# Attention in front of two mixtures of experts: a batch's first two query tiles without separate sinks, values read in place

**Trace summary.** One profiled execution on the slowest core, in us unless ns is written; L12 is line 12 of the kernel. 1 busy time (PEld: TensorE's weight loads), 2 busy tenths in 40 slices (PEclk: granted clock), 3 DMA queues, 4 the chain that ended last, 5 costly groups with the idle time before them and its releaser, 6 DMA issues.

```text
span 1385.8 us, 21528 instructions
## 1 busy us (share of the span) xinstructions
PE 1358.2 (98%) x7415; PEld 1208.2 (87%) x7416; DVE 702.8 (51%) x1310; ACT 450.7 (33%) x871; POOL 423.1 (31%) x595
## 2 busy tenths in 40 slices
PE   8999989999999999999999999999999999999997
PEld 7999678888887899988889999888899999888896
DVE  8886572242645544544444554544444554444453
ACT  6887441241433431322222231312222232212221
POOL 3111021112403550514334160514324160523431
PEclk9999999999999999999999999999999999999999
DMA  6450362130301111110111011110111111110111
GB/s 125 102 113 32 131 224 95 45 121 31 122 0 31 31 31 46 47 31 31 30 30 30 30 30 45 45 30 30 30 30 30 33 33 43 42 31 30 30 45 45
DMA packets 96879, 73.34 MB, mean 53 GB/s; under 512 B 45472, under 2 KB 78272, under 8 KB 96832
## 3 DMA queue, kind: packets, MB, share of 16 engines
q1 hardware_dynamic: 92560, 62.20, 14.9%
q0 software_dynamic: 3904, 10.52, 2.2%
q10 hardware_dynamic: 368, 0.02, 0.0%
HBM read 62.48 MB, written 10.23 MB: 52 GB/s over the span
## 4 chain that ended last, share of the span: by engine, by line
PE 70%; DVE 1%; POOL 1%; issue 0%; ACT 0%; POOLq 0%; DVEq 0%; ACTq 0%
PE ps L2141 37%; PE ps L2116 32%; PE ps L2061 0%; POOL w_lo L738 0%; PE ps L2047 0%; DVE h_lo L1577 0%; ACT w_hi L977 0%; DVE mix L1552 0%; DVE t_u L1589 0%; POOLq L58 0%; PE ps L2070 0%; DVE t_c L1603 0%; POOL out_dram L807 0%; DVE t_u L1608 0%; DVE row_sum L1541 0%
## 5 line engine op out<-in xcount | busy, mean ns | idle before, releaser
L2116 PE MATMUL ps<-x_hi,w_hi 128*128 128x384 f32 x896 | 301.2, 336 | 2.9 <-DVE t_u L1589 1.6
L1619 DVE SCALAR_TENSOR_TENSOR acc<-ps,mix,acc 128x512 f32<-128x512 f32 x180 | 135.0, 751 | 329.3 <-PE ps L2141 329.2
L2141 PE MATMUL ps<-w_hi,h_hi 128*128 128x512 f32 x768 | 300.2, 391 | 0.0
L2116 PE MATMUL ps<-x_hi,w_lo 128*128 128x384 f32 x896 | 299.9, 335 | 0.0
L2116 PE MATMUL ps<-x_lo,w_hi 128*128 128x384 f32 x896 | 299.8, 335 | 0.0
L2141 PE MATMUL ps<-w_hi,h_lo 128*128 128x512 f32 x768 | 299.7, 390 | 0.0
L2141 PE MATMUL ps<-w_lo,h_hi 128*128 128x512 f32 x768 | 299.6, 390 | 0.0
L738 POOL TENSOR_TENSOR w_lo<-w_raw,w_hi 128x256 fp32r<-128x256 f32 x224 | 157.3, 739 | 87.2 <-ACT w_hi L977 87.2
L2116 PEld LDWEIGHTS ps<-x_hi,w_hi 128*128 128x128 f32 x896 | 168.2, 188 | 6.1 <-DVE t_u L1589 2.5
L2141 PEld LDWEIGHTS ps<-w_hi,h_hi 128*128 128x128 f32 x768 | 144.2, 188 | 33.1 <-DVE h_lo L1577 5.3
L2141 PEld LDWEIGHTS ps<-w_hi,h_lo 128*128 128x128 f32 x768 | 144.2, 188 | 30.5
(11 more groups left out here) (306 smaller groups left out, 1742.5 us busy)
## 6 DMA issues: line engine op xcount, KB each, us to landing
w_raw<-in_moe_w_dram SPq DMA_DIRECT2D x64, 256.0 KB, 2.9
w_raw<-in_moe_w_dram SPq DMA_DIRECT2D x16, 1024.0 KB
first_raw<-in_moe_w_dram SPq DMA_DIRECT2D x4, 1024.0 KB, 8.4
stage_a<-in_moe_w_dram SPq DMA_DIRECT2D x4, 1024.0 KB, 5.4
stage_b<-in_moe_w_dram SPq DMA_DIRECT2D x4, 1024.0 KB, 7.4
y_rows_dram<-y_blk POOLq DMA_DIRECT2D x14, 256.0 KB
q_raw<-in_q_dram SPq DMA_DIRECT2D x12, 256.0 KB, 3.3
k_raw<-in_k_dram SPq DMA_DIRECT2D x12, 256.0 KB, 4.2
```

The lines of the kernel that those rows point to most:

```text
L1619: dve.scalar_tensor_tensor(out=acc[:, m, :], in0=ps[:, 4 + t % 3, :], scalar=mix_flat[:, bass.ds(e + m * (E + 1), 1)], in1=acc[:, m, :], o ...
L2116: last = pe.matmul(ps[:, bank, 0:CT], w_part[:, j, w, ks], x_part[:, x, k, cols], start=(opens and k == 0 and h == 0), stop=(k == 1 and h ...
L2141: last = pe.matmul(ps[:, 4 + t % 3, :], h_part[j][:, a, t // 3, ts], w_part[:, 2 * j + a, :], start=(j == 0 and a == 0 and n == 0), stop=( ...
```

**Old kernel.**

- time, median of 3: 1387.85 us (1385.99 to 1389.59)
- profiled execution, its span: 1385.8 us
- TensorE busy over the span: 1358.2 us (98%)
- VectorE, ScalarE, GpSimd busy over the span: 702.8, 450.7, 423.1 us
- from 10 to 20 us: TensorE, VectorE, ScalarE busy: 9.29, 9.25, 6.68 us
- from 20 to 30 us: the same: 8.75, 9.15, 8.08 us
- from 30 to 40 us: the same: 9.20, 7.91, 8.79 us
- from 150 to 200 us (after attention): the same: 42.75, 37.19, 17.68 us

**Computes.**

```python
B, H, S, D = 2, 8, 768, 64
keep = (pos[None, :] < n_sink) | ((rel >= 0) & (rel < window))   # n_sink 4, window 128
scores = np.where(keep, scale * (q @ k.T), -1e9)
a = np.exp(scores - scores.max(-1)); a = a / (a.sum(-1) + 1e-9)
x = a @ v                       # all heads side by side: 1536 x 512
x = moe(x)                      # 8 experts, one per token, hidden size 1024
out = moe2(x)                   # 8 experts, all of them for every token
```

**Modification.** In the first two query tiles of each batch (8 of the 24 steps) the sinks are no longer separate columns: they are keys of tile 0, which is one of the key tiles at hand, and the mask lets them through there. Those steps have no sink scores, no sink masking, no packing, no sink transpose, no sink product. The first tile of a batch works on one key tile in place of two: 128 columns of scores, one transpose and one product per head. In all 24 steps the product with the values reads v_all, where the values were loaded, and the copy to v_use is gone. The setup of the sinks' keys moves behind the first two maskings. Key tile t of a step is then the tile of its parity, as the keys already were.

```diff
+        def with_sinks(s):
+            return s >= 0 and (s // 2) % JT >= 2
+        def columns(s):
+            j = (s // 2) % JT
+            return PART if j == 0 else WIN if j == 1 else CW
+        def key_tiles(s):
+            return 1 if (s // 2) % JT == 0 else 2
...
-                    hold(2 + t)
-                    pool.tensor_tensor(v_use[:, t, :], v_all_flat[:, bass.ds(lin(i, 2 * DM, t * DM), DM)], ones_row,
-                                       ALU.mult).then_inc(v_ready, 1)
...
-                    last = act.activation(pr[:, c % 2, l, :], sc[:, c % 2, l, :], ACT.Exp,
+                    last = act.activation(pr[:, c % 2, l, 0:n], sc[:, c % 2, l, 0:n], ACT.Exp,
...
-                act.activation(pT[:, c % 2, :], banks(4, 2), ACT.Copy).then_inc(pT_ready, 1)
+                n = key_tiles(4 * i + c) * PART
+                act.activation(pT[:, c % 2, :].rearrange("p (l n) -> p l n", l=HH)[:, :, 0:n],
+                               banks(4, 2).rearrange("p (l n) -> p l n", l=HH)[:, :, 0:n], ACT.Copy).then_inc(pT_ready, 1)
...
-                                              in1=okay[:, par, :], op0=ALU.is_ge, op1=ALU.mult))
+                                              in1=okay[:, par, :], op0=ALU.is_lt, op1=ALU.max))
...
-                dve.tensor_reduce(maxs[:, par, :], sc[:, par, :, :], AX.X, ALU.max).then_inc(max_done, 1)
+                dve.tensor_reduce(maxs[:, par, :], sc[:, par, :, 0:columns(4 * i + c)], AX.X, ALU.max) \
+                   .then_inc(max_done, 1)
...
+                if with_sinks(s):
+                    if sinks_to(s) == 1:
+                        pe.wait_ge(sinks_ready, 2)
...
+                    for a in range(2):
+                        sink_out = ps[:, 6, 0:4 * SINKS].rearrange("p (h q s) -> p h q s", h=2, q=2)[:, :, a, :]
+                        last = pe.matmul(sink_out, qT[:, par, a, :],
+                                         k_sink[:, (2 * i + c // 2) // JT, 2 * half + a, :], start=True, stop=True)
...
                 for l in range(HH):
-                    for t in range(2):
+                    for t in range(key_tiles(s)):
 
                         o = head_of(half, l) * D
+                        of = m if t == m % 2 else m - 1
                         last = pe.matmul(ps[:, 7, l * D:(l + 1) * D],
                                          pT[:, par, (2 * l + t) * PART:(2 * l + t + 1) * PART],
-                                         v_use[:, t, o:o + D], start=False, stop=(l == HH - 1 and t == 1),
-                                         skip_group_check=True)
+                                         v_all[:, of, o:o + D], start=(not sinks and t == 0),
+                                         stop=(l == HH - 1 and t == key_tiles(s) - 1), skip_group_check=True)
```

More of the change, by code:

```diff
@@ L168, in attention_moe_moe @@
         v_all = take("v_all", [PART, TILES, DM])
-        v_use = take("v_use", [PART, 2, DM])
         qT = take("qT", [PART, 2, 2, PART])
@@ L299, in attention_moe_moe @@
         sinks_zeroed = sem("sinks_zeroed")
-        v_ready = sem("v_ready")
         before_filled = sem("before_filled")
@@ L441, in tile_of, with sinks_to @@
             return (u % 2) * (TILES // 2) + t
+        def with_sinks(s):
+            return s >= 0 and (s // 2) % JT >= 2
+        def sinks_to(s):
+            return sum(with_sinks(x) for x in range(s + 1))
+        def columns(s):
[3 more added lines that the diff above has]
+            return 1 if (s // 2) % JT == 0 else 2
         def head_of(half, l):
@@ L609, in _ @@
             pool.iota(sink_iota[:, :, :], [[0, HH], [1, SINKS]], base=0, channel_multiplier=0, **imprecise)
-            pool.memset(v_use[:, 1, :], 0.0)
             pool.memset(ones[:, :], 1.0).then_inc(consts_ready, 1)
@@ L644, in _ @@
                 pool.dma_start(y_rows_dram[N + c:N + c + 1, :], zero[0:1, :]).then_inc(y_buffer_free[c], 16)
[L646 to L658, removed]
-                for t in range(2):
[L660 to L663, removed]
-                    hold(2 + t)
-                    pool.tensor_tensor(v_use[:, t, :], v_all_flat[:, bass.ds(lin(i, 2 * DM, t * DM), DM)], ones_row,
-                                       ALU.mult).then_inc(v_ready, 1)
[L667 to L673, removed]
+            for s in range(STEPS):
+                if with_sinks(s):
+                    pool.wait_ge(exp_done, s + 1)
+                    pool.tensor_tensor(sinkp[:, s % 2, :].rearrange("p (l s) -> p l s", l=HH),
+                                       pr[:, s % 2, :, WIN:CW],
+                                       ones[:, 0:HH * SINKS].rearrange("p (l s) -> p l s", l=HH), ALU.mult) \
+                        .then_inc(sinks_packed, 1)
             pool.wait_ge(flag_ready, 1)
@@ L842, in exps @@
                     act.wait_ge(p_transposed, lin(i, 4, c - 1))
+                n = columns(4 * i + c)
                 for l in range(HH):
-                    last = act.activation(pr[:, c % 2, l, :], sc[:, c % 2, l, :], ACT.Exp,
+                    last = act.activation(pr[:, c % 2, l, 0:n], sc[:, c % 2, l, 0:n], ACT.Exp,
                                           bias=negmax[:, c % 2, l:l + 1], scale=SCALE,
@@ L1159, in _ @@
             qk_lo(0, 0)
[L1161 to L1167, removed]
             qk_lo(0, 1)
@@ L1177, in mask_max @@
                 par = c % 2
[L1178 to L1183, removed]
+                if with_sinks(4 * i + c):
+                    dve.tensor_tensor(sc[:, par, :, WIN:CW], ps[:, 6, 0:4 * SINKS].rearrange("p (l s) -> p l s", l=HH),
+                                      sinkcap[:, :, :], ALU.min).then_inc(sinks_masked, 1)
+                j, n = (2 * i + c // 2) % JT, key_tiles(4 * i + c) * PART
+                caps = cap[:, j if j < 2 else 2 + j % 2, 0:n]
+                dve.tensor_tensor(sc[:, par, :, 0:n],
+                                  banks(2 * par, 2).rearrange("p (l n) -> p l n", l=HH)[:, :, 0:n],
+                                  caps.unsqueeze(1).to_broadcast([PART, HH, n]), ALU.min).then_inc(masked, 1)
                 if between is not None:
@@ L1191, in sink_evacuate @@
             def sink_evacuate(i, c):
+                if not with_sinks(4 * i + c):
+                    return
                 dve.wait_ge(p_transposed, lin(i, 4, c + 1))
@@ L1212, in _ @@
             cap_near_sinks(1)
+            dve.wait_ge(sinks_begun, 1)
+            dve.wait_ge(sinks_ready, 1)
+            for h in range(2):
+                rows = slice(h * D, (h + 1) * D)
+                last = dve.tensor_copy(k_sink[rows, :, :, h * SINKS:(h + 1) * SINKS].rearrange("p b a s -> p (b a) s"),
+                                       ps[rows, 6, WIN:WIN + 2 * 4 * SINKS].rearrange("p (a s) -> p a s", s=SINKS))
+            last.then_inc(sinks_ready, 1)
             link(dve.tensor_scalar(cap[:, 2:4, :], okay[:, :, :], KEEP - MASKED, MASKED, ALU.mult, ALU.add))
@@ L1711, in scores @@
                     pe.wait_ge(masked, lin(i, 4, c - 1))
+                s = 4 * i + c
+                keys = key_tiles(s)
                 for a in range(2):
@@ L1715, in scores @@
                         for n, (q_part, k_part) in enumerate(((qs_hi, ks_hi), (qs_hi, ks_lo), (qs_lo, ks_hi))):
[L1716 to L1729, removed]
+                            last = pe.matmul(ps[:, 2 * par + h, a * WIN:a * WIN + keys * PART], q_part[rows, par, a, :],
+                                             k_part[rows, 2 * half + a, 0:keys, :].rearrange("p t n -> p (t n)"),
+                                             start=(n == 0), stop=(n == 2))
@@ new lines, in scores @@
+                if with_sinks(s):
+                    if sinks_to(s) == 1:
+                        pe.wait_ge(sinks_ready, 2)
+                    else:
+                        pe.wait_ge(sinks_masked, sinks_to(s - 1))
+                    if sinks_to(s - 3):
+                        pe.wait_ge(sinkT_ready, sinks_to(s - 3))
+                    for a in range(2):
+                        sink_out = ps[:, 6, 0:4 * SINKS].rearrange("p (h q s) -> p h q s", h=2, q=2)[:, :, a, :]
+                        last = pe.matmul(sink_out, qT[:, par, a, :],
+                                         k_sink[:, (2 * i + c // 2) // JT, 2 * half + a, :], start=True, stop=True)
@@ L1730, in scores @@
                 last.then_inc(scores_done, 1)
             def transpose_p(i, c, last_masked=False):
[L1733 to L1739, removed]
-                for l in range(HH):
-                    for t in range(2):
-                        pe.transpose(ps[:, 4 + l // 2, ((l % 2) * 2 + t) * PART:((l % 2) * 2 + t + 1) * PART],
-                                     pr[:, par, l, t * PART:(t + 1) * PART], ident[:, :])
@@ L1745, in transpose_p @@
[L1745 to L1749, removed]
+                par, s = c % 2, 4 * i + c
+                pe.wait_ge(exp_done, s + 1)
+                if s >= 1:
+                    pe.wait_ge(pT_ready, s)
+                for l in range(HH):
```

(40 more changed lines are left out.)

**Estimate beforehand.** TensorE was taken to bind attention until the lighter steps shift the limit to ScalarE and bank 7's loop. Savings of 4 x 1.2 + 4 x 0.5 = 6.8 us gave 1381.2 us, range 1377.3 to 1384.9.

**Effect.** Run time went down by 0.69%.

With the change the kernel takes 1376.61 us (median of 7 runs, 1374.62 to 1383.82), beside 1387.43 us for the kernel before (median of 7, 1385.99 to 1389.59). The ratio is 0.9931, 95% interval 0.9918 to 0.9944: faster. The medians alone differ by 10.8 us; the ratio says 9.6 us. The one run of 1383.82 us had a mean granted clock (the speed that the chip allowed TensorE, as a share of the full one) of 0.990, where the others had 0.993 to 0.997. The profiled execution has a span of 1373.7 us, 12.1 us less than before.

What follows compares the result with a forecast made beforehand.

Steps and rivals of the forecast that it cites:

- TensorE binds the middle of attention, and the sinks cost 0.8 us of it a step: Middle of attention, 5.13 us a step: TensorE busy throughout; sink work takes about 0.8 us of its time per step.
- In a one-tile step TensorE stops binding and 1.2 us are saved; in a two-tile step 0.5: Eight attention steps: four with one key tile fall to 3.9 us, saving 1.2 each; four with two save 0.5 each.
- The sum for the second batch, 3.4 us: Second batch's first two query tiles: half of the 6.8 us saved in the eight changed attention steps.
- the 0.4 assumed: Scores in a step with one key tile: TensorE loses perhaps 0.4 us of score work.
- the loop through bank 7: One-tile steps: query and key transposes, values and their evacuation share a bank; about as long as ScalarE's 3.7 us.
- The prologue has the same price, 3.4 us: Start of attention: half the 6.8 us saving, priced like the rest because VectorE, fullest there, loses work too.
- The copies that GpSimd loses bring nothing: Attention: GpSimd is busy only 16%, so removing its value copies saves nothing by itself.
- The gain passes through whole: Behind attention: gate, routing and first expert's weights wait for its end, so the whole 6.8 us should reach the total.
- The other side: Lighter attention steps: TensorE idle a third, clock drops, shared bank keeps steps near old length; 1390 us, no separate chance given.

**Why the prediction was right in its sign and short in its size.**

The main cause of the 10.5 us saved in attention is work taken away in the eight steps of the batches' first two query tiles, in two nearly equal parts: the missing key tile (4.5 us) and the sinks' own work (5.0 us). Four kernels that each do one thing more than the last give the parts, by the start of the last store of x and of those between:

| saved, us | first six steps | around the second batch | last five steps | all |
|---|---|---|---|---|
| values read in place, beside the kernel before | 0.31 | 0.00 | 0.64 | 0.95 |
| then the missing key tile dropped | 3.28 | 1.05 | 0.20 | 4.53 |
| then the sinks as keys, their setup later | 2.20 | 2.78 | 0.00 | 4.98 |
| all | 5.79 | 3.83 | 0.84 | 10.46 |

The lines of such a chain must add up, so the sum is no proof. That the parts don't depend on their order was shown around the second batch only: the key tile is worth 1.03 us there with the sinks as keys and 1.05 with the sinks apart. Each figure is from one trace, and two kernels with the same code up to there had their first masking at 11.83 and 11.40 us, so a figure of the first six steps is good to about 0.4 us. The rest of the kernel passed the gain on whole: the routing's index list came 10.5 us earlier.

By the medians the change saved 10.8 us, by the ratio 9.6, where 6.6 were forecast. The median, 1376.61 us, lies 0.7 us below the predicted range of 1377.3 to 1384.9; the ratio puts the time at 1377.9, just inside.

- **TensorE binds the middle of attention, and the sinks cost 0.8 us of it a step.** Right that it binds. The sink work is 1.05 us of TensorE by the starts in the trace; put back, it cost 2.78 us around the second batch, 0.7 us for each of four steps.
- **In a one-tile step TensorE stops binding and 1.2 us are saved; in a two-tile step 0.5.** The sum for the second batch, 3.4 us, was near the measured 3.8. Shared out evenly over its steps, the sink work gave 0.7 us and the key tile 0.5, so 1.2 us in a one-tile step and 0.7 in a two-tile one. The key tile takes about 1.4 us from TensorE in each one-tile step (0.9 of values, 0.4 of transposes, 0.1 of scores, not the 0.4 assumed), and two thirds of that didn't come out. The prediction had ScalarE and the loop through bank 7 as what binds then. The loop does at first: in the turns of 4.83 us TensorE, VectorE and ScalarE wait for one another around bank 7, and of 1.74 us of filler given to TensorE there only 0.56 came out, 0.29 each time, which is the filler less the loop's slack of 0.58. Its length was forecast as 3.9 us and was 4.83, since these turns still hold the full product of an earlier step. In the two shortest turns, 4.18 and 4.13 us, the prediction missed the engine: VectorE, busy for 3.96 and 3.99 us, empties the bank late and TensorE's transposes wait for it.
- **The prologue has the same price, 3.4 us.** This is the term that was mis-sized: the first six steps gave 5.8 us. They are no steady pipeline of TensorE. Before, from the first masking to 28.7 us VectorE works without a break (9.25 and 9.15 us of 10 from 10 to 20 and 20 to 30 us), and up to the third masking the work that it loses moves the rest: TensorE waits for it, and a mask and a maximum of half width are saved in each of the first two steps. Before:

```profile
12.19 1.21 DVE L1182 TENSOR_TENSOR sc<-ps,cap 128x1024 f32<-128x1024 f32 x1
13.44 1.24 DVE L1187 TENSOR_REDUCE maxs<-sc 128x4 f32<-128x1040 f32 x1
...
21.25 0.27 PE L1748 MATMUL ps<-ident,sinkp 128*16 128x128 f32 x1 [1.96 <-DVE sc L1178]
```

And in the kernel after:

```profile
11.83 0.69 DVE L1172 TENSOR_TENSOR sc<-ps,cap 128x512 f32<-128x512 f32 x1 [0.28 <-PE ps L1719]
12.55 0.69 DVE L1178 TENSOR_REDUCE maxs<-sc 128x4 f32<-128x512 f32 x1
```

From the first masking to the third it is 8.82 us before and 6.61 after, 2.2 of the 5.8 us saved. Another 0.4 us lie ahead of the first masking. The other 3.2 us come behind the third masking, where VectorE isn't the only full engine: ScalarE works without a break from 24.64 to 35.09 us before, and is busy for 9.94 of 10 us from 20 to 30 us after (VectorE 9.59, TensorE 7.67). Which of the two each part of them goes to was not separated. Without the key tile 3.28 us were saved in these steps, against 1.05 around the second batch, for the same work removed. The prediction saw VectorE's fullness and then priced the stretch by steps that TensorE binds.
- **The copies that GpSimd loses bring nothing.** Nearly: they brought 0.95 us. One copy ran beside a mask instruction of VectorE that reads two tiles from SBUF, and that took 1.26 us in place of 0.47, in the stretch where VectorE binds. The Trainium skill, page "SBUF — State Buffer", section "🔬 SBUF: two separate sides", says that the port pair which VectorE and GpSimd share is an exclusive lock and not a bandwidth split, taken by a VectorE instruction with two SBUF inputs only against a GpSimd instruction that reads SBUF; the trace agrees, 1.26 against 0.47 us: the instruction started 0.24 us after the copy and ended 0.28 us after the copy's end. And at the end of attention packing was late before: 0.64 us, a wait that the prediction didn't look for.
- **The gain passes through whole.** Right for the 10.5 us of attention, and by luck in part. In two of the test kernels, of similar length in attention, TensorE idled 2.1 to 2.2 us at the branch behind it, which neither the kernel before nor the one after does. The last 1.6 us of the 12.1 between the traces are no gain of attention: before, the granted clock was 0.66 in two stretches of 5 us in the routing, after in one.
- **The other side: the granted clock drops in the lighter steps.** It did not in the trace of the changed kernel, where it was 1.00 in each stretch of 10 us up to 170 us. But the rival is real: with both key tiles computed again and the sinks as keys, it was 0.50 from 29 to 31 us, after two idle times of TensorE of 1.00 and 1.20 us, and cost some 1.5 us by estimate. The changed kernel had idle times of 0.59 and 1.69 us there and kept its clock. Where the run of 1383.82 us lost its clock can't be said, since the trace is of another.

In the sum, the term that was mis-sized is the prologue: 3.4 us forecast, 5.8 measured. The 0.8 us at the end of attention were missing from it, and the second batch's 3.4 us measured 3.8.

**What to carry to other kernels.**

Price a removal stage by stage, by what binds in that stage: the same two halved steps were worth 3.3 us at the start of attention, where VectorE and then ScalarE were busy without a break, and 1.05 us where TensorE had bound the steps. An engine at 16% of its time can still cost, when one of its instructions falls beside one on the path. Compare kernels by when the stage ends, not by the whole time alone, and look at the granted clock inside the stage as well: one test kernel lost some 1.5 us there for a reason other than its work. And count TensorE's slack from start to start, not from the end of a matmul's record: 0.31 us read by ends was 0.58 by starts.

**What the runs showed of the hardware that was not expected.**

Behind attention every engine passes a conditional block whose body isn't run. TensorE passed it without idle time in the kernel before, in the one after and in three test kernels; in two others it stood for 2.09 and 2.15 us with nothing named as the cause. In the first of these the granted clock was then 0.50 from 138 to 140 us, and its twelve transposes took 2.79 us in place of 1.48; in the second, with the longer idle time, it stayed at 1.00. These two kernels took 1247.6 and 1244.5 us from the last store of x to the end, the changed one 1242.2. They differ in the number and place of instructions; whether the fetching of code causes it was not tested.

The same kernel's clock had fallen once before, at the start of attention, behind idle times of 1.00 and 1.20 us, while the changed kernel's stayed at 1.00 behind 0.59 and 1.69 us. The length of an idle time alone doesn't tell in these traces whether the clock falls.

A small second surprise is how little of a width comes back on ScalarE: half the elements in the copy of the transposed probabilities save 0.43 of 1.01 us, and 128 of 256 columns in an exp 0.11 of 0.50. The Trainium skill, page "VectorE: DVE Perf Modes", section "⚠️ The TRN2 errata — SBUF-src ops pay a fixed extra latency per instruction", says that ScalarE's and VectorE's instructions which read SBUF carry a fixed extra cost each. The exp, which reads SBUF, has a large fixed part, in agreement with that: by its 389 ns at 128 columns and 497 at 256, some 280 ns by estimate. How much of it is the extra cost of reading SBUF no run here shows.
